# Attention, routing to experts and a dense layer: the gating matmuls on four column tiles in float32

**Profile.** The page is one execution under the profiler, slowest core; times in us unless marked ns, Lnnn a source line. Parts: engine busy times, 40 slices in busy tenths (PEclk is TensorE's granted clock), DMA queues, the critical chain, the costliest instruction groups (busy, mean ns, idle before and its releaser), DMA issues.

```text
span 1167.6 us, 17935 instructions
## 1 busy us (share of the span) xinstructions
PE 1099.3 (94%) x6226; PEld 912.5 (78%) x6227; DVE 426.1 (36%) x1054; ACT 386.0 (33%) x754; POOL 127.2 (11%) x155
## 2 busy tenths in 40 slices
PE   6999999945999999999977999999999999999998
PEld 4777777624888998899966887887887887887886
DVE  4545555584122233222336333223323223323222
ACT  3555555513112233211433442222222222222222
POOL 4000000028100012000214231000000100000000
PEclk9999999966999999999998999999999999999999
DMA  7565560537931215111112002001000100000000
GB/s 242 162 204 175 169 207 11 218 106 280 401 114 36 72 36 180 59 49 36 36 62 65 1 20 81 10 1 47 27 1 36 36 0 36 0 0 36 1 1 36
DMA packets 44419, 95.92 MB, mean 82 GB/s; under 512 B 7376, under 2 KB 11472, under 8 KB 43856
## 3 DMA queue, kind: packets, MB, share of 16 engines
q1 hardware_dynamic: 40368, 82.14, 20.9%
q0 software_dynamic: 4000, 13.11, 3.4%
HBM read 54.35 MB, written 40.89 MB: 82 GB/s over the span
## 4 chain that ended last, share of the span: by engine, by line
PE 89%; DVE 3%; DMA 2%; ACT 2%; POOL 1%; issue 1%; POOLq 0%; SPq 0%; DVEq 0%; ACTq 0%
PE banks L1405 21%; PE banks L1391 21%; PE banks L1340 13%; PE banks L1353 12%; PE banks L1205 7%; PE banks L1167 5%; PE banks L1186 5%; DMA w_raw<-in_w 2%; PE banks L1292 1%; PE banks L1328 1%; PE banks L1378 1%; PE banks L1216 1%; DVE g_lo L1134 1%; DVE g L1131 1%; ACT relu L737 1%
## 5 line engine op out<-in xcount | busy, mean ns | idle before, releaser
L1131 DVE SCALAR_TENSOR_TENSOR g<-relu,banks 128x512 f32<-128x512 f32 x96 | 66.1, 688 | 286.1 <-ACT relu L737 286.1
L737 ACT ACTIVATE relu<-banks,three 128x512 f32<-128x512 f32 x96 | 66.1, 689 | 294.2 <-PE banks L1391 294.2
L1405 PE MATMUL banks<-w_out_hi,g_hi 128*128 128x512 f32 x384 | 152.7, 398 | 2.9 <-DVE g_lo L1134 2.9
L1391 PE MATMUL banks<-yt_hi,w_in_hi 128*128 128x512 f32 x384 | 149.5, 389 | 1.5 <-DVE yt_lo L1113 1.5
L1405 PE MATMUL banks<-w_out_lo,g_hi 128*128 128x512 f32 x384 | 149.8, 390 | 0.0
L1405 PE MATMUL banks<-w_out_hi,g_lo 128*128 128x512 f32 x384 | 149.7, 390 | 0.0
L1391 PE MATMUL banks<-yt_hi,w_in_lo 128*128 128x512 f32 x384 | 149.5, 389 | 0.0
L1391 PE MATMUL banks<-yt_lo,w_in_hi 128*128 128x512 f32 x384 | 149.4, 389 | 0.0
L1340 PE MATMUL banks<-xe_hi,w_hi 128*128 128x256 f32 x448 | 128.8, 287 | 6.2 <-DVE xe_lo L1065 4.3
L1340 PE MATMUL banks<-xe_lo,w_hi 128*128 128x256 f32 x448 | 127.7, 285 | 0.0
L1340 PE MATMUL banks<-xe_hi,w_lo 128*128 128x256 f32 x448 | 127.6, 285 | 0.0
(11 more groups left out here) (189 smaller groups left out, 1624.0 us busy)
## 6 DMA issues: line engine op xcount, KB each, us to landing
qk_raw<-in_qk_t SPq DMA_DIRECT2D x16, 778.0 KB, 5.7
w_raw<-in_w SPq DMA_DIRECT2D x24, 512.0 KB, 12.3
x_sorted<-zeros SPq DMA_DIRECT2D x20, 512.0 KB, 7.0
xe<-x_sorted SPq DMA_DIRECT2D x14, 512.0 KB, 4.0
y_sorted<-ye SPq DMA_DIRECT2D x14, 512.0 KB, 3.0
v_raw<-in_v SPq DMA_DIRECT2D x16, 384.0 KB, 8.2
x_plain<-x_all SPq DMA_DIRECT2D x4, 1536.0 KB, 13.0
out_y<-od SPq DMA_DIRECT2D x6, 1024.0 KB, 4.3
```

What stands on the lines that cost most here:

```text
L737: nc.scalar.activation(relu3[:, j % 2, :], bank[j % 2][:], ACT.Relu, bias=three[:]).then_inc(f_relu, 1)
L1131: nc.vector.scalar_tensor_tensor(g6[:, j % 2, :], relu3[:, j % 2, :], 6.0, bank[j % 2][:], ALU.min, ALU.mult).then_inc(g6_ready, 1)
L1391: last = nc.tensor.matmul(bank[j % 2][:], w[:, c, j * P:(j + 1) * P], y[:, p, c, :], start=n == 0, stop=n == 3 * KC - 1)
L1405: last = nc.tensor.matmul(bank[4 + r][:], g[:, j % 2, r * P:(r + 1) * P], w[:, j, :], start=j == 0 and n == 0, stop=j == J2 - 1 and n == 2)
```

**Old kernel.**

| what | value |
| --- | --- |
| median of three runs | 1171.48 us |
| the profiled execution's own time | 1169.48 us |
| its span in the profile | 1167.6 us |
| TensorE busy | 1099.3 us (94%) |
| VectorE busy | 426.1 us (36%) |
| ScalarE busy | 386.0 us (33%) |
| GpSimd busy | 127.2 us (11%) |
| share of TensorE in the chain that ended last | 89% |

**Reference program.**

```python
# attention: 4 batches, 8 heads, 768 positions, head size 64; band of 128 keys and 4 sinks
scores = np.where(keep, scale * (q @ k.T), -1e9)
a = exp(scores - max); a /= sum(a) + 1e-9
x = (a @ v)                              # 3072 tokens x 512
# mixture of experts: 8 experts, 512 -> 1024 -> 512
logits = x @ w_gate + modality_bias[modality_id]      # 3072 x 8
e_idx = np.argmax(logits, axis=1)
gate_w = softmax(logits)[e_idx]
out[mask] = gate_w[mask, None] * (np.maximum(x[mask] @ w1[e], 0.0) @ w2[e])
# dense layer: 512 -> 2048 -> 512
h = out @ w_in
y = (h * np.clip(h + 3.0, 0.0, 6.0) / 6.0) @ w_out
```

**Change tried.** The gating works in plain float32, with no split into high and low parts. Token tiles are taken in two halves of twelve; a half is four groups of three tiles (384 tokens). For each chunk of 128 features, TensorE transposes the four groups into four banks, ScalarE copies the groups 0 and 2 and VectorE the groups 1 and 3, and four matmuls with 32 weight columns each (8 of them used, the others zero) go to four column tiles of the array, each with a group of its own as the moving operand. Their results lie in four quadrants of the partitions of one bank. Three full transposes per half turn the logits back, and VectorE adds each half to the bias once. The cast of token numbers, the wide gate weights and the modality bias are made by VectorE in the attention, ahead of its third pair of heads; GpSimd clears the wide weights at the start.

```diff
+    QUADS = 4
+    RUN = TILES // (2 * QUADS)
+    T3 = RUN * P
...
-        wg_hl = sa("wg_hl", [P, KC, 2 * NE], F32R)
+        wg_wide = sa("wg_wide", [P, KC, P // QUADS])
...
-        xt_hi = sf("xt_hi", [P, 4, T2], F32R)
-        xt_lo = sf("xt_lo", [P, 4, T2], F32R)
-        logits_t = sf("logits_t", [2 * NE, N])
+        xt = sf("xt", [P, 2, QUADS, T3])
+        logits_t = sf("logits_t", [P, 2, T3])
...
+            nc.gpsimd.memset(wg_wide[:], 0.0)
...
+            for n in range(0, 2 * KC * QUADS, 2):
+                at = n // QUADS
+                act.wait_ge(xt_turned, n + 1)
+                if at >= 2:
+                    act.wait_ge(xt_used, at - 1)
+                nc.scalar.copy(xt[:, at % 2, n % QUADS, :], bank[n % QUADS][:, 0:T3]).then_inc(xt_act, 1)
+                if n == (KC + 1) * QUADS:
+                    copy_logits(0)
+            copy_logits(1)
...
+            def prepare_gating():
...
+                mod_bit = r_one[:, 0].bitcast(I32)
+                dve.wait_ge(gating_loaded, 48)
+                nc.vector.tensor_copy(wg_wide[:, :, 0:NE], wg[:]).then_inc(wg_ready, 1)
+                nc.vector.tensor_copy(token[:], token_f[:])
+                link(nc.vector.tensor_scalar(mod_bit, mod_i[:, :, 0], 1, None, ALU.bitwise_and))
+                link(nc.vector.tensor_copy(r_one[:, 1], mod_bit))
+                link(nc.vector.tensor_scalar(r_one[:, 2], r_one[:, 1], -1.0, 1.0, ALU.mult, ALU.add))
+                link(nc.vector.tensor_tensor(r_tok[:, 0], per_token(r_one[:, 1]), per_expert(bias_b[:, 1, :]), ALU.mult))
+                link(nc.vector.tensor_tensor(r_tok[:, 1], per_token(r_one[:, 2]), per_expert(bias_b[:, 0, :]), ALU.mult))
+                link(nc.vector.tensor_tensor(r_tok[:, 0], r_tok[:, 0], r_tok[:, 1], ALU.add))
+
             def band_attention():
                 for t in range(UNITS + 5):
+                    if t == 2 * BLOCKS:
+                        prepare_gating()
...
-            for i in range(KC * TILES // SUB):
-                dve.wait_ge(xt_high, i + 1)
-                nc.vector.tensor_tensor(xt_lo[:, i % 4, :], bank[i % 4][:], xt_hi[:, i % 4, :], ALU.subtract).then_inc(xt_low, 1)
...
-            link(nc.vector.tensor_tensor(logits, halves[:, :, 1, :], logits, ALU.add))
-            link(nc.vector.tensor_tensor(logits, halves[:, :, 0, :], logits, ALU.add))
+            def add_logits(b):
+                dve.wait_ge(logits_back, b + 1)
+                mine = logits.rearrange("p (b j r) e -> p b j r e", b=2, j=QUADS)[:, b]
+                turned = bank[6 + b][:, 0:RUN * P].rearrange("p (r j x) -> p j r x", r=RUN, j=QUADS)[:, :, :, 0:NE]
+                link(nc.vector.tensor_tensor(mine, turned, mine, ALU.add))
+
+            for n in range(1, 2 * KC * QUADS, 2):
+                at = n // QUADS
+                dve.wait_ge(xt_turned, n + 1)
+                if at >= 2:
+                    dve.wait_ge(xt_used, at - 1)
+                nc.vector.tensor_copy(xt[:, at % 2, n % QUADS, :], bank[n % QUADS][:, 0:T3]).then_inc(xt_dve, 1)
+            add_logits(0)
+            add_logits(1)
...
+            def turn_step(at):
+                b, c = at // KC, at % KC
+                for j in range(QUADS):
+                    n = at * QUADS + j
+                    if at >= 1:
+                        pe.wait_ge(xt_dve if n % 2 else xt_act, n // 2 - 1)
+                    for r in range(RUN):
+                        t = (b * QUADS + j) * RUN + r
+                        last = nc.tensor.transpose(bank[j][:, r * P:(r + 1) * P],
+                                                   x_all[:, t // BLOCKS, t % BLOCKS, c * P:(c + 1) * P], ident[:])
+                    last.then_inc(xt_turned, 1)
+
+            def gate_step(at):
+                b, c = at // KC, at % KC
+                pe.wait_ge(xt_act, 2 * at + 2)
+                pe.wait_ge(xt_dve, 2 * at + 2)
+                for j in range(QUADS):
+                    quad = slice(j * (P // QUADS), (j + 1) * (P // QUADS))
+                    last = nc.tensor.matmul(bank[4 + b][quad, 0:T3], wg_wide[:, c, :], xt[:, at % 2, j, :],
+                                            start=c == 0, stop=c == KC - 1)
+                last.then_inc(xt_used, 1)
+
+            def turn_logits(b):
+                pe.wait_ge(logits_copied, b + 1)
+                for r in range(RUN):
+                    last = nc.tensor.transpose(bank[6 + b][:, r * P:(r + 1) * P], logits_t[:, b, r * P:(r + 1) * P], ident[:])
+                last.then_inc(logits_back, 1)
+
+            pe.wait_ge(wg_ready, 1)
+            for at in range(2 * KC + 1):
+                if at < 2 * KC:
+                    turn_step(at)
+                if at >= 1:
+                    gate_step(at - 1)
+                if at == KC + 2:
+                    turn_logits(0)
+            turn_logits(1)
```

More of the change, by code:

```diff
@@ L248, in attention_to_experts_program @@
         xt_turned = sem("xt_turned")
-        xt_high = sem("xt_high")
-        xt_low = sem("xt_low")
-        wg_split = sem("wg_split")
+        xt_act = sem("xt_act")
+        xt_dve = sem("xt_dve")
+        wg_ready = sem("wg_ready")
+        prep_step = sem("prep_step")
         xt_used = sem("xt_used")
@@ L657, in _, with copy_logits @@
                 each_head(act, all_keys_head)
-            def copy_logits(g):
-                act.wait_ge(xt_used, KC * (g + 1))
-                nc.scalar.copy(logits_t[:, g * T2:(g + 1) * T2], bank[4 + g % 2][0:2 * NE, :]).then_inc(logits_copied, 1)
-            for i in range(KC * TILES // SUB):
[L665 to L671, removed]
+            def copy_logits(b):
+                act.wait_ge(xt_used, KC * (b + 1))
+                nc.scalar.copy(logits_t[:, b, :], bank[4 + b][:, 0:T3]).then_inc(logits_copied, 1)
+            for n in range(0, 2 * KC * QUADS, 2):
[7 more added lines that the diff above has]
+            copy_logits(1)
             act.wait_ge(centred, 1)
@@ L826, in _, with per_token, per_expert, link @@
             dve.sem_inc(normalized, 1)
+            TS = [P, TILES, NE]
+            def per_token(x):
+                return x.unsqueeze(2).broadcast_to(TS)
+            def per_expert(x):
+                return x.unsqueeze(1).broadcast_to(TS)
+            def prepare_gating():
+                prepared = [0]
+                def link(ins):
+                    prepared[0] += 1
+                    ins.then_inc(prep_step, 1)
+                    dve.wait_ge(prep_step, prepared[0])
+                mod_bit = r_one[:, 0].bitcast(I32)
[8 more added lines that the diff above has]
+                link(nc.vector.tensor_tensor(r_tok[:, 0], r_tok[:, 0], r_tok[:, 1], ALU.add))
             def band_attention():
                 for t in range(UNITS + 5):
+                    if t == 2 * BLOCKS:
+                        prepare_gating()
                     if t < UNITS:
@@ L910, in link @@
                 dve.wait_ge(step, steps[0])
[L912 to L933, removed]
@@ L935, in _ @@
-            for i in range(KC * TILES // SUB):
-                dve.wait_ge(xt_high, i + 1)
-                nc.vector.tensor_tensor(xt_lo[:, i % 4, :], bank[i % 4][:], xt_hi[:, i % 4, :], ALU.subtract).then_inc(xt_low, 1)
-                if i < len(biases):
-                    biases[i]()
-            dve.wait_ge(logits_back, 1)
-            logits = r_tok[:, 0]
-            halves = bank[6][:, 0:TILES * 2 * NE].rearrange("p (t h e) -> p t h e", h=2, e=NE)
-            link(nc.vector.tensor_tensor(logits, halves[:, :, 1, :], logits, ALU.add))
@@ L1264, in _ @@
             pe.wait_ge(normalized, HEADS + 1)
[L1265 to L1298, removed]
@@ L1299, in _ @@
-            gate_chunk(CH - 2)
-            gate_chunk(CH - 1)
-            turn_logits(TILES // SUB - 1).then_inc(logits_back, 1)
+            def turn_step(at):
[9 more added lines that the diff above has]
+                    last.then_inc(xt_turned, 1)
```

**Forecast.** The prediction took TensorE to set the gating's time: the stage, some 22 us, would end 7 us earlier, less 0.5 us charged in the attention, 6 to 6.5 us off in sum. It forecast 1165.2 us, range 1160.5 to 1170.5 us.

**After the run.** Faster: a run takes 0.79% less time than it did.

In the first comparison the changed kernel took 1160.74 us (median of five runs, 1158.78 to 1163.41) against 1170.9 us; the ratio is 0.9921 with a 95% interval of 0.9909 to 0.9933, which is 9.2 us less (the two medians lie 10.2 us apart). In a second comparison the same two kernels stood at 1162.17 and 1169.56 us, a ratio of 0.993 (0.991 to 0.995), which is 8.2 us less (7.4 us between the medians). By the ratios the change made the kernel faster by 8 to 9 us, and by 6 to 11 us within their intervals. The forecast was 6 to 6.5 us.

A forecast was written before the change was run, and what follows sets the result against it.

The forecast's parts named there:

- TensorE bounds the gating: Gating, 214.88 to about 242.9 us: waits run almost wholly over TensorE's transposes and gating matmuls, never idle in the middle 15 us.
- 1.5 us for this end: End of the gating stage: a drain of 1.5 us, counted in the stage's sum.
- the four column tiles run at once: Gating matmuls: a group's four float32 matmuls over 384 columns run side by side; eight groups cost 7.6 us.
- the rival with 1187 us: Gating matmuls one after another: 3.8 us per group, 23 us more, kernel near 1187 us; slower by over 0.2% had 0.09.
- The other rival: Gating matmuls: column tiles overlap only in twos, kernel near 1172 us, no change; within 0.2% had 0.10.
- A group at 0.95 us: Gating: four float32 matmuls over 384 columns, scaled by 384/260 from the attention's 0.64 us score pair, cost 0.95 us.
- Transposes at 0.11 us: Gating: the 96 transposes stay, at 0.11 us each, 10.6 us in all.
- 1.2 us off the start: Gating's start: most of the wait for VectorE's preparation before the first transpose goes, about 1.2 us.
- 0.5 us charged for that preparation: Attention: some 2.2 us of chained VectorE work moves there; TensorE hardly waits for VectorE, so 0.5 us is charged.
- 1.7 us lost to the half clock: Gating's start: 1.7 us lost to TensorE's half clock, expected to stay.
- the whole shift reaches the end: After the gating: routing and the first expert's weight load wait for the logits, so a shift should reach the end.
- some 22 us: Gating stage: some 22 us from about 213.6 us, ending near 235.6 us, 7 us earlier.

**Why the prediction was right.**

The main cause: the gating works in plain float32, and its matmuls are cheap because four of them run side by side on four column tiles of TensorE, at 0.78 us for a group of four. With the same matmuls made to follow one another at full width a group took 2.58 us and the kernel 1174.64 us, 5.4 us longer than the kernel before (ratio 1.0046, interval 1.0029 to 1.0062) and 12.5 us longer than the changed kernel in the same comparison (1162.17 us). The changed kernel's own gain is 8 to 9 us. In its first profile the gating stage is 8.1 us shorter: 3.9 us in the stretch that TensorE fills without a gap, 2.9 us at the stage's end, where the split into two reduced-precision parts had its last chain of copies and a subtraction, and 1.3 us at its start, where TensorE had waited for VectorE's preparation.

- **That TensorE bounds the gating, so that its own time is what counts.** Right for most of the stage, not for its end. TensorE has no gap from 216.5 to 231 us after the change (14.50 us busy of 14.50), as it had none in the middle of the stage before. In the last 4.40 us of the stage before, though, TensorE waited for ScalarE's copies and VectorE's subtraction, and in plain float32 this end took 1.50 us, with column tiles and without them; with the preparation moved alone it took 4.41 us. The forecast had put 1.5 us for this end into its sum, so its size was right, but among what goes it did not name it.
- **That the four column tiles run at once.** Right, and it decided the sign. The forecast named the rival with 1187 us if they ran one after another; the run that forces this took 1174.64 us. The direction of that rival held, and its price was too high, since 3.8 us per group had been scaled from the attention's score matmuls and 2.58 us was measured. The other rival, that they overlap only in twos, is ruled out by 0.78 us for the group, little more than the 0.645 us of one such matmul in a row of them.
- **A group at 0.95 us.** This was the term with the largest error in size. It was scaled from two score matmuls on row tiles (260 columns, 0.64 us for both). Such a pair with 128 columns takes 0.42 us in the chain of waits of the kernel before, so by these two rows about 0.2 us do not grow with the columns, and 384 columns would cost 0.85 us (both are estimates). Measured were 0.78 us, so eight groups cost 6.3 us instead of 7.6 us.
- **Transposes at 0.11 us.** A little low: right behind a group on column tiles, twelve of them take 1.46 us, but 1.31 us behind a full-width matmul (0.109 us each). Five such sets cost 0.75 us that the sum did not have. The Trainium skill, on the page "TensorEngine Tiling (Array Packing)", section "Key Properties", says that a change of the tiling mode drains the engine. The traces fit that, with 0.15 us per return to full width: the first weight load of the transposes starts together with them (217.00 us), while in the full-width run it starts 0.3 us ahead of them (218.71 against 219.03 us). No run separates a drain from that later load.
- **1.2 us off the start, from the preparation moved into the attention.** Right. With the preparation moved and nothing else, the first transpose came 1.28 us earlier and the kernel took 1.4 us less (ratio 0.9988, interval 0.9978 to 0.9998).
- **0.5 us charged for that preparation in the attention.** Too careful: no cost shows. It holds VectorE for 1.95 us, and the pairs of heads still follow at 12.42 us. TensorE's waits for VectorE stay at 0.3 us each.
- **1.7 us lost to the half clock at the start of the gating, expected to stay.** It stayed in both profiles of the changed kernel, at 1.5 us (4.31 us for the first 24 transposes against 2.84 us at full clock) and 2.5 us (5.38 us). That was chance in part: it was absent in the profiles of two other variants, behind a wait of the same length, and between the two executions of the changed kernel it made the stage differ by 1.3 us.
- **That the whole shift reaches the end.** Right. From the finished logits to the last instruction, six profiles of four kernels show 923.9 to 925.6 us, whenever the gating ended.

Put together, the forecast gave the stage some 22 us from the first transpose to the last addition; 21.2 us and 22.5 us were measured in the two profiles of the changed kernel. The gating became shorter by 8.1 us in the first profile and by 6.8 to 6.9 us in the second, against a forecast of 7 us. What the first profile shows beyond the 8.1 us is mostly not of the change: 1.6 us came from an earlier rise of TensorE's clock at the start of the attention, and in the second profile of the same kernel the attention ended later than before the change (213.04 against 212.53 us). The forecast was 2 to 3 us short of the gain by the ratios; 0.5 us of that is the charge for the preparation, 1.3 us the groups less 0.75 us for the transposes, and the rest is no larger than the spread of the runs (1168.0 to 1171.7 us over thirteen runs of the kernel before). The time of 1165.2 us was also counted from a first median of 1171.48 us, while the kernel before stood at 1170.9 and 1169.56 us in the two comparisons. The mechanism was right for the main part, and the sum for the stage came out because errors of both signs in its terms partly cancel. That the first median fell inside the range, by 0.2 us, was partly luck.

What stays open: why the clock is at half speed at the first transposes in some executions and not in others. The wait ahead of them is 1.56 us in both profiles of the changed kernel and in the two variants without the drop, so its length alone does not decide. No run was made for this. Nor was the split into two parts run on column tiles, so what the tiles would give to it is not known.

**What to carry to other kernels.**

Where a matmul has few output columns and TensorE sets the pace, several independent groups of moving data on column tiles can pay for plain float32: here four matmuls cost 0.78 us side by side and 2.58 us in a row, and without the tiles the same float32 gating would have lost to the split into two reduced-precision parts. Work that does not depend on the stage before belongs into that stage's slack, on an engine that is not waited for; 1.95 us of it vanished here. Look also at how a stage ends: 2.9 us of the gain lay where TensorE, which sets the pace before, waited for a last chain of small steps on other engines. When two profiles are compared, divide the span at events that both have, and take a second profile of each: 1.6 us of the first difference here lay in a stage that the change had not made faster.

**What the runs showed of the hardware.**

Four column tiles gave 3.3 times the rate of the same matmuls in a row (2.58 / 0.78), not 4. The Trainium skill, on the page "TensorE: Matmul & The Clock Gate", section "Measured speedup vs the span model", gives 2.38 times for three column tiles; the share of the ideal is about the same here (0.83 here, 0.79 there). Its model there, the time of one matmul and about 4 ns for each further tile, gives an estimate of 0.66 us from the 0.645 us that one matmul takes here in a row of full-width ones; the measurement, 0.78 us, decides.

At the start of the attention TensorE runs at about half rate for a time that differs between executions of one and the same kernel. The first scores in the chain of waits, of the changed kernel's first profile:

```profile
11.93 1.24 PE banks L1184 x4
...
13.78 0.64 PE banks L1184 x4
```

and of its second:

```profile
11.92 1.24 PE banks L1184 x4
...
13.78 1.17 PE banks L1184 x4
...
15.99 1.17 PE banks L1184 x4
```

From the same start, the scores go from 1.17 or 1.24 us to 0.64 us after one step in the first and after three in the second. By the end of the first pair of heads that is 2.1 us (28.05 against 30.19 us), a quarter of the whole effect of the change. The stretches of the profile print a granted clock of 1.00 for this time too, but the trace's first record of the clock, at full speed, comes only at 13.65 us in the first profile and at 18.57 us in the second. In the four other profiles it comes at 16.91, 17.55, 17.78 and 18.01 us, and their first pairs of heads end in the same order, at 29.39, 29.68, 29.77 and 29.84 us.
